# Experts placed by token count, rows per place, and layer 1's low weight parts on VectorE

**Profiler page.** How to read it: one execution, slowest core, us unless ns; L and a number is a source line. 1 busy time by engine, 2 the same in 40 slices (tenths; PEclk the granted TensorE clock), 3 DMA queues, 4 the chain that set the end, 5 groups by cost and what they waited for, 6 DMA issues and landing times.

```text
span 616.0 us, 10029 instructions
## 1 busy us (share of the span) xinstructions
PE 575.7 (93%) x3996; PEld 530.4 (86%) x3997; DVE 325.1 (53%) x637; ACT 284.2 (46%) x581; POOL 165.3 (27%) x146
## 2 busy tenths in 40 slices
PE   6789978999999999998679999999999999999993
PEld 6687768899999999998579989898989989898982
DVE  0116997568867876886334536254463536254410
ACT  1029960567756765763004525344453535344420
POOL 5004582143264255224130030121203030121001
PEclk9789997799999999999788999999999999999998
DMA  8991235995584675654180453616446353320000
GB/s 273 400 390 57 111 155 165 328 346 199 197 293 166 215 276 173 242 197 156 24 225 20 136 197 104 231 54 236 137 154 210 137 193 91 127 57 17 21 18 14
DMA packets 47347, 103.85 MB, mean 169 GB/s; under 512 B 11774, under 2 KB 11774, under 8 KB 47296
## 3 DMA queue, kind: packets, MB, share of 16 engines
q1 hardware_dynamic: 39328, 86.23, 39.7%
q0 software_dynamic: 6080, 16.85, 8.3%
q10 hardware_dynamic: 1888, 0.07, 0.2%
HBM read 91.14 MB, written 14.91 MB: 172 GB/s over the span
## 4 chain that ended last, share of the span: by engine, by line
PE 85%; DVE 5%; DMA 5%; issue 2%; ACT 1%; SPq 1%; POOL 0%; POOLq 0%; DVEq 0%
PE bank L1074 8%; PE bank L1092 8%; PE bank L1078 7%; PE bank L1079 7%; PE bank L1080 7%; PE bank L1124 7%; PE bank L1126 7%; PE bank L1125 7%; PE bank L1055 4%; PE bank L1076 4%; PE bank L1094 4%; PE bank L1109 3%; DMA vin<-in_v 3%; PE bank L960 3%; PE bank L949 2%; PE bank L1003 2%
## 5 line engine op out<-in xcount | busy, mean ns | idle before, releaser
L846 DVE TENSOR_TENSOR w2l<-w2raw,w2h 128x512 fp32r<-128x512 f32 x128 | 88.7, 693 | 61.4 <-ACT w2h L579 60.7
L446 POOL DMA_INDIRECT out_rows<-yrow,rows_of x24 | 26.2, 1093 | 236.0 <-ACT yrow L639 236.0
L1078 PE MATMUL bank<-xt,w1h 128*128 128x384 f32 x256 | 86.8, 339 | 0.0
L1080 PE MATMUL bank<-xt,w1l 128*128 128x384 f32 x256 | 86.4, 337 | 0.0
L1079 PE MATMUL bank<-xt,w1h 128*128 128x384 f32 x256 | 86.4, 337 | 0.0
L579 ACT CAST w2h<-w2raw 128x512 fp32r<-128x512 f32 x128 | 78.5, 613 | 0.0
L1124 PE MATMUL bank<-w2h,ht 128*128 128x512 f32 x192 | 77.0, 401 | 0.0
L1126 PE MATMUL bank<-w2h,ht 128*128 128x512 f32 x192 | 75.8, 395 | 0.0
L1125 PE MATMUL bank<-w2l,ht 128*128 128x512 f32 x192 | 75.7, 394 | 0.0
L1074 PE MATMUL bank<-xt,w1h 128*128 128x384 f32 x256 | 75.7, 366 | 0.0
L1092 PE MATMUL bank<-ht,w2h 128*128 128x384 f32 x256 | 74.6, 362 | 0.0
(11 more groups left out here) (122 smaller groups left out, 1008.2 us busy)
## 6 DMA issues: line engine op xcount, KB each, us to landing
w1raw<-in_moe_w SPq DMA_DIRECT2D x16, 2048.0 KB, 9.5
w2raw<-in_moe_w SPq DMA_DIRECT2D x16, 2048.0 KB, 9.4
x_dram<-xa SPq DMA_DIRECT2D x6, 792.0 KB, 3.3
qin<-in_q SPq DMA_DIRECT2D x4, 1152.0 KB, 14.4
kin<-in_k SPq DMA_DIRECT2D x3, 1152.0 KB, 17.5
vin<-in_v SPq DMA_DIRECT2D x3, 1152.0 KB, 18.6
kin<-in_k SPq DMA_DIRECT2D x2, 576.0 KB, 5.7
vin<-in_v SPq DMA_DIRECT2D x2, 576.0 KB, 6.8
```

Of the source, the lines that this page charges most:

```text
L846: V.tensor_tensor(w2l[:, f, :], w2raw[g % 2][:, f, :], w2h[:, f, :].bitcast(F32), ALU.subtract)\
L1078: T.matmul(ps, w1h[:, c, cols], xth[:, c, 0:n], start=(c == 0), stop=False)
L1080: last = T.matmul(ps, w1l[:, c, cols], xth[:, c, 0:n], start=False, stop=(c == KC - 1))
```

**Starting point.**

- median of 3: 615.45 us (615.11 to 616.36)
- the profiled execution: 617.93 us, span 616.0 us
- TensorE busy: 575.7 us (93%)
- VectorE busy: 325.1 us (53%)
- ScalarE busy: 284.2 us (46%)
- GpSimd busy: 165.3 us (27%)
- DMA: 103.85 MB, mean 169 GB/s
- chain that ended last: PE 85%, DVE 5%, DMA 5%, issue 2%, ACT 1%

**Task.**

```python
kv = np.einsum('bhsd,bhse->bhde', k, v)            # 4 x 8 x 576 x 64
out = np.einsum('bhsd,bhde->bhse', q, kv)
x = out / sqrt(mean(out * out) + 1e-06) * g_norm   # N = 2304 rows, D = 512
# layer 1, E = 8 experts, F = 1024
do_compute = x @ w_skip > 0
e_idx = np.argmax(logits, axis=1)
for e in range(E):
    h = np.maximum(xc[mask] @ w1[e], 0.0)
    y[mask] = gate_w[mask, None] * (h @ w2[e])
out[do_compute] = xc + y
# layer 2: the first `capacity` = 576 tokens of each expert
h = np.maximum(np.einsum('ecd,edf->ecf', disp, w1), 0.0)
y = np.einsum('ecf,efd->ecd', h, w2)
out[i] = gate_w[i] * y[expert_idx[i], pos[i]]
```

**Patch.** Experts are now handled by place. Place 0 is always expert 0; the other seven places take the experts in falling order of their token counts. Every place has its own number of rows: 192, 192, 176, 168, 160, 152, 152, 144 in layer 1 and 352, 384, 352, 328, 312, 304, 288, 272 in layer 2, where all had 192 and 384. The routing stage computes the order from the counts, sorts the table of rows by it, and SyncE reads the expert of a place from a register to load its weights. Layer 2's second weights are loaded once its order is known. The first w2 is loaded once the keys and values are done, not after the attention outputs. All four low parts of each of layer 1's w1 are made by VectorE, where GpSimd made two of them.

```diff
@@ -41,23 +41,27 @@
     class Layer:
-        def __init__(self, first, n, region, w1, w2, before):
-            self.first, self.n, self.region = first, n, region
-            self.tiles = [(s, min(P, n - s)) for s in range(0, n, P)]
-            self.nt = len(self.tiles)
+        def __init__(self, first, sizes, region, w1, w2, before):
+            self.first, self.sizes, self.region = first, sizes, region
+            self.n = max(sizes)
+            self.tiles = [[(s, min(P, n - s)) for s in range(0, n, P)] for n in sizes]
+            self.nt = len(self.tiles[0])
             self.w1, self.w2 = w1, w2
             self.results = before
-            self.group = 2 if n <= 256 else 1
+            self.group = 2 if self.n <= 256 else 1
             self.groups = KC // self.group
             self.turned = first * (KC // 2)
-    L1 = Layer(0, 192, N, w1, w2, 0)
-    L2 = Layer(E, 384, CAP, w1b, w2b, E * L1.nt)
+            self.more = (region - min(sizes) + BLOCK - 1) // BLOCK
+    L1 = Layer(0, [192, 192, 176, 168, 160, 152, 152, 144], N, w1, w2, 0)
+    L2 = Layer(E, [352, 384, 352, 328, 312, 304, 288, 272], CAP, w1b, w2b, E * L1.nt)
     LAST = L2.results + E * L2.nt
     for L in (L1, L2):
-        assert L.n % BLOCK == 0 and L.region % BLOCK == 0
+        assert len(L.sizes) == E and all(len(t) == L.nt for t in L.tiles)
+        assert L.sizes[1:] == sorted(L.sizes[1:], reverse=True)
...
@@ -280,13 +287,11 @@
         def w1_split(eng, g):
-            eng.wait_ge(w1_lo_pool, KC // 2 * (min(g, E) + 1))
-            eng.wait_ge(w1_lo, KC // 2 * (min(g, E) + 1) + KC * max(g - E, 0))
-        def turned_ps(L, i):
-            return TR[i % 2].rearrange("p (k n) -> p k n", k=L.group)[:, :, 0:L.n]
+            eng.wait_ge(w1_lo, KC * (g + 1))
+        def turned_ps(L, e, i):
+            return TR[i % 2].rearrange("p (k n) -> p k n", k=L.group)[:, :, 0:L.sizes[e]]
         @block.sync
         def _(sp):
...
@@ -300,13 +305,20 @@
                     sp.dma_start(qin[u][a::2, :, :], q[2 * u + a].rearrange("h (p j) d -> p h (j d)", j=J))\
                         .then_inc(q_in[u], 16)
+            def weights(L, t, e, split):
+                if e == 0:
+                    return t[0].rearrange(f"(c p) {split} -> p c {split}", p=P)
+                i = sp.value_load(L.order[0:1, e:e + 1], min_val=0, max_val=E - 1)
+                return t[bass.ds(i, 1)].rearrange(f"a (c p) {split} -> p (a c) {split}", p=P)
             def load_w1(L, e):
                 u = (L.first + e) % 2
-                sp.dma_start(w1raw[u][:], L.w1[e].rearrange("(c p) f -> p c f", p=P)).then_inc(w1_in[u], 16)
+                sp.dma_start(w1raw[u][:], weights(L, L.w1, e, "f")).then_inc(w1_in[u], 16)
             def load_w2(L, e):
                 u = (L.first + e) % 2
-                sp.dma_start(w2raw[u][:], L.w2[e].rearrange("(c p) d -> p c d", p=P)).then_inc(w2_in[u], 16)
+                sp.dma_start(w2raw[u][:], weights(L, L.w2, e, "d")).then_inc(w2_in[u], 16)
             overflow = Overflow(sp, "sp")
...
@@ -322,12 +334,20 @@
             for u in range(2):
                 load_q(u)
             load_w1(L1, 0)
+            sp.wait_ge(kv_done, NB)
+            load_w2(L1, 0)
             def store_weights(n):
                 sp.wait_ge(weighted, n)
                 for a in range(NT // J):
                     sp.dma_start(token_rows(x_dram)[:, a, :, WCOL], weight[:, a * J:(a + 1) * J],
                                  allow_slow_non_contiguous=True).then_inc(w_out, 16)
+            def second_weights(L):
+                sp.wait_ge(known, 1 if L is L1 else 2)
+                sp.wait_ge(L.rows_in[0], rows_landed(L, 0))
+                load_w1(L, 1)
+                load_w2(L, 1)
             for n in range(NCH):
                 t = n * CHUNK
...
@@ -336,12 +356,7 @@
                     .then_inc(x_out, 16)
             sp.wait_ge(x_out, 16 * NCH)
             store_weights(1)
-            sp.wait_ge(kv_done, NB)
-            sp.wait_ge(o_done, NT)
-            load_w2(L1, 0)
-            sp.wait_ge(L1.rows_in[0], rows_landed(L1, 0))
-            load_w1(L1, 1)
-            load_w2(L1, 1)
+            second_weights(L1)
             def prefetch(L, e):
...
@@ -352,14 +367,17 @@
                 sp.wait_ge(w2_lo, FC * (g + 1))
                 load_w2(nxt, i)
-            for e in range(E):
+            for e in range(E - 1):
                 prefetch(L1, e)
+            w1_split(sp, E - 1)
+            sp.wait_ge(w2_lo, FC * E)
             for w in range(2):
                 sp.wait_ge(y_out[w], 16 * (L2.results // 2))
             overflow.run(L1, overflow_weights)
             for a in range(NT // J):
                 sp.dma_start(lgd[:, a * J:(a + 1) * J, :], token_rows(x_dram)[:, a, :, D:WCOL]).then_inc(lgd_in, 16)
             store_weights(2)
+            second_weights(L2)
             for e in range(E - 2):
                 prefetch(L2, e)
             for w in range(2):
...
@@ -400,17 +424,13 @@
                     out=x_dram, out_offset=bass.IndirectOffsetOnAxis(ap=none[:], axis=0),
                     in_=xa[:, NT - 1, :], in_offset=None, bounds_check=N - 1, oob_is_err=False).then_inc(ov_out, 16)
+            pool.wait_ge(kv_done, 1)
+            G.memset(kvx[3][:], 0.0).then_inc(cleared, 1)
             pool.wait_ge(params, 16 * 6)
             for t in range(NT):
                 pool.wait_ge(normed, t + 1)
                 row = xa[:, t, 0:D].rearrange("p (h d) -> p h d", h=NH)
                 G.tensor_tensor(row, row, g8[:].unsqueeze(1).to_broadcast([P, NH, HD]), ALU.mult).then_inc(scaled, 1)
-            def split_w1(g):
-                for c in range(KC // 2):
-                    pool.wait_ge(w1_hi, KC * g + c + 1)
-                    G.tensor_tensor(w1l[:, c, :], w1raw[g % 2][:, c, :], w1h[:, c, :].bitcast(F32), ALU.subtract)\
-                        .then_inc(w1_lo_pool, 1)
             overflow = Overflow(pool, "pool")
...
@@ -448,9 +468,6 @@
                         in_=yrow[r % 2][0:n, 0:L.width], in_offset=None,
                         bounds_check=N - 1, oob_is_err=False).then_inc(y_out[r % 2], 16)
-            pool.wait_ge(kv_done, NB)
-            pool.wait_ge(o_done, NT)
-            split_w1(0)
             for L in (L1, L2):
                 pool.wait_ge(placed, 1 if L is L1 else 2)
                 if L is L1:
...
@@ -460,7 +477,6 @@
                 for e in range(len(L.rows)):
                     gather(L, e)
                 if L is L1:
-                    split_w1(1)
                     G.tensor_copy(turn[:, :, 0:P], ident[:].unsqueeze(1).to_broadcast([P, KC, P])).then_inc(turn_sb, 1)
                     G.tensor_copy(turn[:, :, P:P + E], gates[:, :, E + 1:GH]).then_inc(turn_sb, 1)
                 if L is L2:
...
@@ -475,13 +491,11 @@
                                 in_=zero[:], in_offset=None, bounds_check=N - 1, oob_is_err=False).then_inc(zeroed, 16)
                         pool.wait_ge(zeroed, 16 * NT)
                 for e in range(E):
-                    if L is L1 and e + 2 <= E:
-                        split_w1(e + 2)
                     scatter(L, e)
                     if e + len(L.rows) < E:
                         pool.wait_ge(t_done, L.turned + L.groups * (e + 1))
                         if L is L2:
-                            pool.wait_ge(gslot_sb, e + 1)
+                            pool.wait_ge(gslot_sb, L.nt * (e + 1))
                         gather(L, e + len(L.rows))
                 overflow.run(L, overflow_rows)
...
@@ -592,23 +609,26 @@
                 act.wait_ge(yt_done, i + 1)
                 if i >= 2:
                     act.wait_ge(yt_sb, i - 1)
-                A.copy(ypart[d % 2][:], Y[d % 2][:, L1.n:2 * L1.n]).then_inc(yt_part, 1)
+                n = L1.sizes[e]
+                A.copy(ypart[d % 2][:, 0:n], Y[d % 2][:, n:2 * n]).then_inc(yt_part, 1)
             def features(L, e, half):
                 if L is L2 and half == 0:
                     act.wait_ge(L.rows_in[e % len(L.rows)], rows_landed(L, e))
-                    A.copy(gslot[:, e * L.nt:(e + 1) * L.nt], L.rows[e % len(L.rows)][:, :, WCOL]).then_inc(gslot_sb, 1)
+                    for t, (s, n) in enumerate(L.tiles[e]):
+                        col = e * L.nt + t
+                        A.copy(gslot[0:n, col:col + 1], L.rows[e % len(L.rows)][0:n, t, WCOL:WCOL + 1]).then_inc(gslot_sb, 1)
                 k = L.group
                 for i in range(half * L.groups // 2, (half + 1) * L.groups // 2):
                     act.wait_ge(t_done, L.turned + L.groups * e + i + 1)
-                    A.copy(xth[:, i * k:(i + 1) * k, 0:L.n], turned_ps(L, i)).then_inc(xt_hi, 1)
+                    A.copy(xth[:, i * k:(i + 1) * k, 0:L.sizes[e]], turned_ps(L, e, i)).then_inc(xt_hi, 1)
             def exps(n):
                 act.wait_ge(shifted, n)
                 A.activation(ex[:], sh[:], ACT.Exp).then_inc(exped, 1)
+            exps(1)
             split_w1(0, range(KC))
```

(109 more changed lines are left out.)

37 lines of the change are left out of this document (23 added, 14 removed).

**Forecast.** The prediction took TensorE to bound the kernel in both expert layers. Its terms, 19 + 21 - 6 - 3 - 1.5, made 29.5 us saved, from 615.45 to about 587 us, 8 times in 10 within 579 to 595.

**After the run.** The edit saved 5.3% of the run time.

The kernel after took 583.71 us (582.59 to 584.14), the kernel before on the same chip 615.9 us (615.11 to 618.03): ratio 0.9469, 95% interval 0.9441 to 0.9497, so about 32 us or 5.3% faster. No expert overflowed its place: the trace holds no instruction of the overflow loop.

What follows compares the result with a forecast made beforehand.

Steps and rivals of the forecast that it cites:

- VectorE's pace: Layer 1's hidden blocks: at 144 rows TensorE wants 0.86 us, VectorE 1.05; over eight blocks and six experts 6 us lost.
- the wait at each expert's start: Layer 1: the last w1 low part comes behind the third down group, so TensorE may wait; 3 us lost.
- the longer routing chain: Routing, in both layers: a longer chain of small operations, twice, costs 1.5 us.
- Layer 1's rows: Layer 1's products: 200 rows fewer in all at 0.096 us per row (64 pairs x 0.287 / 192), 19 us saved.
- Layer 2's rows: Layer 2's up product: 480 rows fewer at 0.044 us per row (96 x 0.175 / 384), 21 us saved.
- the early w2: Ahead of layer 1: the earlier load of the first w2 was off the chain and brings nothing.

**Why the prediction's total was right and several of its terms were not.**

The forecast was 587 us with a range of 579 to 595, from a sum of 29.5 us saved; 583.7 us were measured, about 32 us saved. The main cause is the one forecast: products with fewer moving columns on a TensorE that was busy without a break. With layer 1 put back alone to 192 rows everywhere, the kernel took 594.06 us and its layer 1 11.1 us more in the trace; with layer 2 put back alone to 384 rows, 602.22 us and 16.7 us more in layer 2. That is 27.8 of the 33.6 us between the two profiled executions.

That the total came out within 4 us was in part luck, since errors cancelled. Forecast were 19 and 21 us for the rows of layers 1 and 2, less 6 us for VectorE's pace, 3 for the wait at each expert's start and 1.5 for the longer routing chain. Found were 11.1 and 17 us for the rows, less nothing for VectorE's pace and 4.5 us for the wait at each expert's start, no loss by the longer chain, and 10 us that the prediction had put at nothing: 7.3 us ahead of layer 1, 1.6 us of TensorE's clock at its start and 1.1 us between the layers. By blocks of time that is 7.3, 8.2 (11.1 less 4.5 plus 1.6), 1.1 and 17.0 us.

**Layer 1's rows: forecast 19 us, measured 11.** Layer 1's products come in pairs on new weights each: a wide one with two columns per row of the expert, then a narrow one with one column per row. The failed step is "64 pairs x 0.287 / 192 is 0.096 us per row", which takes the pair's cost as proportional to all its columns. A pair fell from 0.287 us at 192 rows to 0.25 at 152, 0.0009 us per row where the step had 0.0015. Only the wide product's columns count: with the narrow product cut to 64 columns the pair still took 0.29 and 0.25 us. At layer 2's 0.45 ns per column the wide one with 384 columns takes 0.173 us, which leaves 0.11 us for the narrow one at any width from 64 to 192. The trace of the kernel before already held this: a pair of 384 and 192 columns took 0.287 us where layer 2's product of 384 took 0.175, so the 192 columns cost 0.112 us, more than the 0.087 of half a wide one. The Trainium skill, page "TensorE: Matmul & The Clock Gate", section "LDWEIGHTS (loading the stationary operand)", puts a weight load at its columns divided by 1.2, in ns, which is an estimate of 107 ns for 128 columns; section "Back-to-back issue gap" says that the spacing is set by load and product together. The trace agrees, with about 0.11 us. That the next load is what holds the narrow product is an inference from this agreement; no run changed the number of weight columns.

**Layer 2's rows: forecast 21 us, 17.0 us found in the trace from its first product on.** Here the proportional step was nearly right: 0.175 us at 384 columns, 0.133 at 288, 0.127 at 272, a slope of 0.43 ns per column where 0.46 was used, which makes 20 us, and the up products did take 20.3 us less than with 384 rows everywhere. But 3.6 us went to something not forecast: transposes of a row tile with 56 rows or fewer. From the start of six transposes to the next product's start it was 0.57 us with a third tile of 128 rows and 1.00 to 1.07 us with one of 56 to 16; that is over 0.4 us, twice per expert, for four experts, of which the tiles of 72 and 96 rows gave 0.1 us back. Timeline of PEld, the weight loads, in the kernel after:

```profile
428.14 0.29 PEld L1106 LDWEIGHTS bank<-ident,rows 128*128 128x128 f32 x2
428.60 0.40 PEld L1106 LDWEIGHTS bank<-ident,rows 56*128 56x128 f32 x3 [0.17 <-issue]
```

A pause of 0.17 us stands ahead of loads of 56 rows, which the loads with 72 rows and more don't show. It was not new: in layer 1 of the kernel before, whose second tile has 64 rows, a load of 64 rows comes 0.12 us after the load of 128 rows ahead of it has ended. Why is left open.

**VectorE holding back layer 1's blocks: forecast 6 us, measured about none.** A hidden block is an eighth of the up product: four pairs on TensorE, then three operations on VectorE. The step set VectorE's 1.05 us per block against 0.86 us on TensorE and let the slower engine set the pace. TensorE's four pairs never got to 0.86: at 152 rows they take 1.0 us, beside VectorE's 1.05. So most of this error came from the pair's price and had the opposite sign: layer 1 by rows was forecast as 13 us, against 11. Not all of it: by the same rule 1.05 against 1.0 us would still lose 1 to 2 us over the six experts (an estimate from these two rows), and no idle time of TensorE shows inside the up products. Eight blocks with 0.05 us too much are 0.4 us, and TensorE does transposes next, which may be what hides them; no run shows it.

**The wait at each expert's start: forecast 3 us, measured 4.5.** The mechanism was right and the size too small: the down product is made in four groups, and with all four low parts of the next expert's w1 on VectorE, the last is made only behind the third of them. Timelines of DVE and PE around one such start:

```profile
233.02 1.22 DVE L881 TENSOR_TENSOR w1l<-w1raw,w1h 128x1024 fp32r<-128x1024 f32 x1 [0.56 <-ACT w1h L575]
...
233.49 0.23 PE L1145 MATMUL bank<-ht,w2l 128*128 128x152 f32 x1
234.30 0.41 PE L1125 MATMUL bank<-xt,w1h 128*128 128x304 f32 x1 [0.58 <-DVE w1l L881]
```

From the last narrow product's start to the next wide one's are 0.81 us, where 0.07 is usual: 0.74 us lost. The list of waits gives only 3.3 us over seven starts, since a modelled end hides the first part of each gap. With each part made one group sooner, in a kernel otherwise the same, layer 1 went from 159.0 to 154.4 us and the kernel to 578.9 us.

**The start of layer 1: forecast no gain from the early w2 and a longer chain, measured 7.3 us earlier.** This was the largest miss after the pair's price. The step said that the early load of the first w2 "was off the chain and brings nothing", and put the first expert's two w1 low parts, which GpSimd made in the kernel before, at nothing here. The prediction asked what they would cost VectorE, not what they cost it while they ran on GpSimd. On the routing chain two VectorE steps took 2.35 and 2.02 us beside them and 0.31 and 0.42 without, 3.6 us. TensorE was idle for 3.81 us ahead of the products that count the tokens and make the table of rows, and then ran them from 93.17 to 101.78 us, at a granted clock of 0.50 from 94 to 98 us, the 1.2 GHz level. The kernel after waited 0.17 us there and ran them from 89.13 to 95.6 us at 1.00: 6.5 us for 8.6. With only those two parts moved, the row table came 5.4 us sooner, but layer 1 began 2.7 us sooner and the kernel gained 1.4 us by the medians and 2.3 by the ratio, as the gather then ran beside the 2 MB of the first w2 and took 6.85 us for 4.34. With only the early w2 taken back from the new kernel, the gather took 5.95 us, layer 1's second expert began 2.1 us later and the kernel took 586.05 us. So the two belong together: the one frees the chain, the other the DMA engines for the gather that follows. These two add up to 4.8 of the 7.3 us; the rest was not told apart. The Trainium skill, page "GPSIMD Engine Reference", section "8. Key points", says that GpSimd shares its SBUF interfaces with VectorE, with contention for VectorE instructions in a 2-port mode or with two SBUF inputs. The trace agrees: the steps with two tensor inputs in SBUF ended 0.2 us after GpSimd's instruction, and the reduction with one input, 0.30 us long beside it, was not held.

**The longer routing chain: forecast 1.5 us, not found as a loss.** The steps from the counts run while TensorE makes the table. Nine further small steps on VectorE, 102.83 to 104.65 us in layer 1, do lie on the chain, 1.8 us, but inside a stretch that became 7.3 us shorter. The changeover to layer 2 was 1.1 us shorter in all; its parts were not told apart.

**What to carry to other kernels.**

Price a narrower product from two widths in the trace, not from one divided by its columns: a product after a fresh weight load had a floor here (0.11 us), and only what is above it shrinks. A kernel with products of several widths holds the check already. Before work is moved off GpSimd or onto it, look at what VectorE does beside it on the chain, above all at steps with two tensors from SBUF: steps of 0.3 us that take 2 us there are worth more than the work moved. When one step of a chain is made shorter, look at what the next one, here a gather, will then run beside.

**What was not expected of the hardware.**

- A TensorE product on new weights of 128 columns cost about 0.11 us (the pair less 0.45 ns per column of its wide product) at 64, 152 and 192 columns alike; 272 and 384 cost 0.127 and 0.175 us.
- VectorE steps with two tensor inputs in SBUF (0.31 and 0.42 us alone) took 2.35 and 2.02 us, to 0.2 us past the end of the GpSimd subtraction beside them; a VectorE reduction in the same stretch kept its 0.30 us, and a step with one of two inputs in PSUM its 0.75 us.
- Transposes of row tiles with 56 rows or fewer have 0.17 us of pause ahead of their weight load: at 56 rows 1.07 us from the start of six to the next product instead of 0.57 with full tiles. With 72 and 96 rows there is none; with 64 rows, in layer 1, it is 0.12 us.
